# Attention ahead of two expert layers: queries split four heads at a time, sinks and payload in another order

**Profiler page.** One profiled execution on the slowest core, in us unless ns is written; L12 is line 12 of the kernel. 1 busy time (PEld: TensorE's weight loads), 2 busy tenths in 40 slices (PEclk: granted clock), 3 DMA queues, 4 the chain that ended last, 5 costly groups with the idle time before them and its releaser, 6 DMA issues. The chain is left out here.

```text
span 1081.5 us, 23681 instructions
## 1 busy us (share of the span) xinstructions
PE 999.1 (92%) x5772; PEld 837.5 (77%) x5773; DVE 523.5 (48%) x1535; ACT 503.3 (47%) x1260; POOL 273.4 (25%) x359
## 2 busy tenths in 40 slices
PE   6999989998569999999999999949999999999996
PEld 4888978887458888888888888737888888888884
DVE  4888788887646543456362663564211132111132
ACT  5777777786515532445353552515222243222242
POOL 3334443443631111121131111111111122111121
PEclk6999999999789999999999999979999999999998
DMA  5334343446047241155142551027411124111110
GB/s 195 143 136 169 140 167 119 148 154 214 35 171 291 83 149 40 42 184 172 53 157 74 181 187 40 30 78 266 148 49 39 39 85 158 39 48 40 39 39 3
DMA packets 45123, 122.88 MB, mean 114 GB/s; under 512 B 6060, under 2 KB 6940, under 8 KB 42016
## 3 DMA queue, kind: packets, MB, share of 16 engines
q1 hardware_dynamic: 36064, 99.44, 26.9%
q0 software_dynamic: 8880, 22.43, 5.9%
q10 hardware_dynamic: 144, 0.60, 0.2%
HBM read 98.86 MB, written 25.46 MB: 115 GB/s over the span
## 5 line engine op out<-in xcount | busy, mean ns | idle before, releaser
L892 PE MATMUL h_ps<-slots,xhi 128*128 (+1 forms) x440 | 181.1, 412 | 5.2 <-DVE xlo L1044 4.8
L892 PE MATMUL y_ps<-slots,hThi 128*128 x440 | 180.8, 411 | 3.9 <-DVE hTlo L1100 3.9
L894 PE MATMUL y_ps<-slots,hTlo 128*128 x440 | 174.2, 396 | 0.0
L893 PE MATMUL y_ps<-slots,hThi 128*128 x440 | 173.9, 395 | 0.0
L893 PE MATMUL h_ps<-slots,xhi 128*128 (+1 forms) x440 | 173.7, 395 | 0.0
L894 PE MATMUL h_ps<-slots,xlo 128*128 (+1 forms) x440 | 173.3, 394 | 0.0
L1100 DVE TENSOR_TENSOR hTlo<-hT_ps,hThi 128x512 fp32r<-128x512 f32 x110 | 70.8, 685 | 181.5 <-ACT hThi L1023 181.5
L1044 DVE TENSOR_TENSOR xlo<-x_ps,xhi 128x512 fp32r<-128x512 f32 x57 | 39.3, 690 | 240.0 <-ACT xhi L998 239.8
L992 ACT ACTIVATE hid<-h_ps 128x512 f32<-128x512 f32 x110 | 65.9, 599 | 192.0 <-PE h_ps L894 192.0
L1018 ACT ACTIVATE yrow<-y_ps,paybuf 128x512 f32<-128x512 f32 x55 | 37.9, 688 | 216.4 <-PE y_ps L894 216.4
L346 PE MATMUL attn_out<-values,probsT 128*128 128x64 f32 x704 | 97.2, 280 | 20.4 <-DVE xrow L558 9.0
(11 more groups left out here) (176 smaller groups left out, 1701.7 us busy)
## 6 DMA issues: line engine op xcount, KB each, us to landing
staging<-in_w SPq DMA_DIRECT2D x48, 1024.0 KB, 6.5
raw<-in_qk SPq DMA_DIRECT2D x24, 1040.0 KB, 4.9
xin<-bucket SPq DMA_DIRECT2D x57, 256.0 KB, 2.7
values<-in_v SPq DMA_DIRECT2D x24, 256.0 KB, 5.0
bucket<-zeros POOLq DMA_DIRECT2D x10, 264.0 KB, 2.3
bucket<-zeros SPq DMA_DIRECT2D x6, 264.0 KB, 2.2
paybuf<-bucket POOLq DMA_DIRECT2D x55, 8.0 KB, 2.1
consts<-in_consts ACTq DMA_DIRECT2D x1, 584.0 KB, 6.9
```

The source lines that it names most:

```text
L892: pe.matmul(out, lhs_hi[:, c, :], hi, start=(start and k == 0), stop=False, skip_group_check=True)
L893: pe.matmul(out, lhs_hi[:, c, :], lo, start=False, stop=False, skip_group_check=True)
L894: mm = pe.matmul(out, lhs_lo[:, c, :], hi, start=False, stop=(stop and k == len(chunks) - 1), skip_group_check=True)
```

**Starting point.**

| what | value |
|---|---|
| median of 3 runs | 1081.7 us (1079.13 to 1087.68) |
| the profiled execution | 1083.08 us |
| its span in the trace | 1081.5 us |
| TensorE matmul busy | 999.1 us, 92% of the span |
| VectorE busy | 523.5 us, 48% |
| ScalarE busy | 503.3 us, 47% |
| GpSimd busy | 273.4 us, 25% |
| 120 to 140 us: TensorE, VectorE, ScalarE, GpSimd busy, of 20 us | 18.65, 16.15, 15.41, 8.39 us |
| 160 to 180 us: the same | 18.53, 16.60, 14.96, 8.37 us |

**Task.**

```python
def _attn_ref(q, k, v, n_sink, window):          # q, k, v: 4 x 8 x 768 x 64; n_sink 4, window 128
    scores = scale * np.matmul(q, k.transpose(0, 1, 3, 2))
    keep = is_sink | in_window                   # pos < 4, or 0 <= query - key < 128
    scores = np.where(keep, scores, -1000000000.0)
    scores = scores - np.max(scores, axis=-1, keepdims=True)
    a = np.exp(scores)
    a = a / (np.sum(a, axis=-1, keepdims=True) + 1e-09)
    return np.matmul(a, v).astype(np.float32)

def reference(**kwargs):
    attn_out = _attn_ref(**attn_kwargs)
    x = attn_out.transpose(0, 2, 1, 3).reshape(B * S, H * D)      # 3072 rows of 512
    x = _moe_ref(x=x, **moe_kwargs)              # top-1 of 8 experts, 512 -> 1024 -> 512, relu
    return _moe2_ref(x=x, **moe2_kwargs)         # the same with a bias by modality
```

**Modification.** ScalarE and VectorE split the queries of four heads in one operation, in every second step; the keys are still rounded and subtracted two heads at a time. `QUAD` is 4. GpSimd gathers the sinks' probabilities of a block ahead of the key subtraction of that step. TensorE's wait for `sink_ready` moves from before the products of the block's last pair to the sink product behind them. VectorE copies the payload before it waits for `attn_out` and normalises.

```diff
--- before.py
+++ after.py
@@ -30,6 +30,8 @@
 NBLK = S // P
 PAIRS = H // 2
 STEPS = NBLK * PAIRS
+QUAD = H // 2
+QSTEPS = STEPS // 2
 BAND = NSINK + P
 KEYS = P + NSINK + P
 SIDE = P + NSINK
@@ -219,10 +221,10 @@
 
         return i if (c == 1) == (i % 2 == 1 or i == 0) else i - 1
 
-    def parts(j):
+    def parts(j, count):
 
         i, k, g = of(j)
-        heads = slice(2 * k, 2 * k + 2)
+        heads = slice(2 * k, 2 * k + count)
         both = raw[:, g % 2, :]
         return ((both[:, 0:H * P].rearrange("p (h n) -> p h n", h=H)[:, heads, :], q_parts[:, g % 2, heads, :]),
                 (both[:, H * P:].rearrange("p (h n) -> p h n", h=H)[:, heads, :], k_hi[:, heads, g % 2, :]),
@@ -284,8 +286,9 @@
     def _(pe):
         def scores(s, b):
             i, k, g = of(s)
-            pe.wait_ge(q_split, b * STEPS + (s + 1))
             pe.wait_ge(k_split, b * STEPS + (s + 1))
+            if s % 2 == 0:
+                pe.wait_ge(q_split, b * STEPS + (s + 2))
             if has(b, s - 2):
                 pe.wait_ge(probs_ready, b * STEPS + (s - 1))
             lo = P if i == 0 else 0
@@ -338,8 +341,6 @@
                 pe.wait_ge(values_loaded[i], (b + g // NBLK) * 16 + 16)
             if k == 0 and has(b, 4 * g - 1):
                 pe.wait_ge(x_ready, b * NBLK + g)
-            if k == PAIRS - 1:
-                pe.wait_ge(sink_ready, b * NBLK + (g + 1))
             for hh in range(2):
                 h = 2 * k + hh
                 for c in range(1 if i == 0 else 0, 2):
@@ -351,6 +352,7 @@
             if k == PAIRS - 1:
                 if isinstance(b, int) and b == 0:
                     pe.wait_ge(vsink_split, 1)
+                pe.wait_ge(sink_ready, b * NBLK + (g + 1))
                 bb = b + g // NBLK
                 pe.matmul(o_ps[:, :], sinkT[:, :], vsink[:, bass.ds(bb, 1), :].rearrange("p a n -> p (a n)"),
                           start=False, stop=True, skip_group_check=True).then_inc(out_ready, 1)
@@ -413,14 +415,16 @@
         act.dma_start(dram["consts_sb"][:, 0:FIRST_CONST], dram["consts"][:, 0:FIRST_CONST])\
            .then_inc(dram["const_loaded"][0], 16)
 
-        def round_parts(j, b):
+        def round_keys(j, b):
             i, k, g = of(j)
             if k == 0:
                 act.wait_ge(raw_loaded[g % 2], b * (NBLK // 2 * 16) + (g // 2 + 1) * 16)
-
-            (q, q_hi), (keys, keys_hi), _ = parts(j)
+            _, (keys, keys_hi), _ = parts(j, 2)
+            nc.scalar.copy(keys_hi, keys).then_inc(k_rounded, 1)
+
+        def round_quad(j, b):
+            (q, q_hi), _, _ = parts(j, QUAD)
             nc.scalar.activation(q_hi, q, ACT.Copy, scale=SCALE).then_inc(q_rounded, 1)
-            nc.scalar.copy(keys_hi, keys).then_inc(k_rounded, 1)
 
         def exps(s, b):
             i, k, g = of(s)
@@ -452,8 +456,10 @@
                 out_T(s - 1, b)
             if has(b, s):
                 exps(s, b)
+            if s % 2 == 1 and has(b, s + 3):
+                round_quad(s + 3, b)
             if has(b, s + 4):
-                round_parts(s + 4, b)
+                round_keys(s + 4, b)
             if isinstance(b, int) and b == 0 and s == 2:
                 act.wait_ge(vsink_loaded, 16 * H)
                 for rows in (low, mid):
@@ -481,8 +487,10 @@
             if piece is not None:
                 stream.split_hi(nc, act, 0, 0, piece)
 
-        for j in range(PAIRS):
-            round_parts(j, 0)
+        for j in range(0, PAIRS, 2):
+            round_keys(j, 0)
+            round_keys(j + 1, 0)
+            round_quad(j, 0)
         walk(act, step)
 
     @block.vector
@@ -513,11 +521,11 @@
             dve.wait_ge(dve_own, 4)
 
         def split_q(j, b):
-            (q, q_hi), _, _ = parts(j)
+            (q, q_hi), _, _ = parts(j, QUAD)
             lower = slice(DH, P)
-            dve.wait_ge(q_rounded, b * STEPS + (j + 1))
+            dve.wait_ge(q_rounded, b * QSTEPS + (j // 2 + 1))
             nc.vector.scalar_tensor_tensor(out=q_hi[lower], in0=q[lower], scalar=SCALE, in1=q_hi[lower].bitcast(F32),
-                                           op0=ALU.mult, op1=ALU.subtract).then_inc(q_split, 1)
+                                           op0=ALU.mult, op1=ALU.subtract).then_inc(q_split, 2)
 
         def highest(s, b):
             i, k, g = of(s)
@@ -546,17 +554,17 @@
             nc.vector.reciprocal(rsum[:, :], denom[:, :]).then_inc(norm_own, 1)
 
         def normalise(g, b):
+            if has(b, 4 * (g - 2)):
+
+                dve.wait_ge(scattered[g % 2], b * 16 * (NBLK // 2) + 16 * (g // 2))
+            tile = b * NBLK + g
+            nc.vector.tensor_copy(xrow[:, g % 2, D:ROW],
+                                  pay[:, bass.ds(tile, 1), :].rearrange("p a w -> p (a w)"))
             dve.wait_ge(norm_own, b * 2 * NBLK + (2 * g + 2))
             dve.wait_ge(out_ready, b * NBLK + (g + 1))
-            if has(b, 4 * (g - 2)):
-
-                dve.wait_ge(scattered[g % 2], b * 16 * (NBLK // 2) + 16 * (g // 2))
             nc.vector.tensor_tensor(xrow[:, g % 2, 0:D].rearrange("p (h d) -> p h d", h=H),
                                     o_ps[:, :].rearrange("p (h d) -> p h d", h=H),
-                                    rsum[:, :].unsqueeze(2).broadcast_to([P, H, DH]), ALU.mult)
-            tile = b * NBLK + g
-            nc.vector.tensor_copy(xrow[:, g % 2, D:ROW],
-                                  pay[:, bass.ds(tile, 1), :].rearrange("p a w -> p (a w)")).then_inc(x_ready, 1)
+                                    rsum[:, :].unsqueeze(2).broadcast_to([P, H, DH]), ALU.mult).then_inc(x_ready, 1)
 
         def choose(g, b):
             dve.wait_ge(logits_out, b * NBLK + (g + 1))
@@ -575,8 +583,8 @@
                 highest(s, b)
             if s % 4 == 1 and has(b, s - 2):
                 normalise((s - 2) // 4, b)
-            if has(b, s + 3):
-                split_q(s + 3, b)
+            if s % 2 == 0 and has(b, s + 2):
+                split_q(s + 2, b)
             if has(b, s - 1):
                 out_T(s - 1, b)
             if s % 4 == 0 and has(b, s - 1):
@@ -596,8 +604,7 @@
                 first_used(nc, dve, dram["first_own"][0], cst, carry, dram["firstf"][0], dram["first"][0], score, score1,
                            dram["first_known"][0])
 
-        for j in range(3):
-            split_q(j, 0)
+        split_q(0, 0)
         dve.wait_ge(dram["const_loaded"][0], 16)
         nc.vector.tensor_copy(identb[:, :], ident)
         nc.vector.tensor_copy(masks[:, :, :].rearrange("p a n -> p (a n)"), cst("masks")).then_inc(setup, 1)
@@ -630,16 +637,16 @@
                                   .broadcast_to([P, 3, H, NSINK])).then_inc(sink_gathered, 1)
 
         def split_k(j, b):
-            _, (keys, keys_hi), keys_lo = parts(j)
+            _, (keys, keys_hi), keys_lo = parts(j, 2)
             pool.wait_ge(k_rounded, b * STEPS + (j + 1))
             pool.sem_inc(pool_steps, 1)
             nc.gpsimd.tensor_tensor(keys_lo, keys, keys_hi.bitcast(F32), ALU.subtract).then_inc(k_split, 1)
 
         def step(s, b):
+            if s % 4 == 3 and has(b, s):
+                gather_sinks((s - 3) // 4, b)
             if has(b, s + 3):
                 split_k(s + 3, b)
-            if s % 4 == 3 and has(b, s):
-                gather_sinks((s - 3) // 4, b)
             if s % 4 == 2 and has(b, s - 7):
                 scatter((s - 7) // 4, b)
             piece = first_piece(s, b)
```

**Estimate beforehand.** Only TensorE's waits in attention could be won, with VectorE's unbroken run up to the row giving most back: 0.1 us a block, 2.5 us over 24 blocks, off 1081.5 us. Predicted 1079 us, range 1072 to 1086.

**Outcome.** The edit cost 1.5% of the run time.

The changed kernel took 1101.94 us (median of 4 runs, 1098.87 to 1104.4) where the kernel before took 1083.62 us beside it: a ratio of 1.0148, 95% interval 1.0111 to 1.0185. It is slower: the ratio, which stands for fast runs beside each other, makes it about 16 us, the two medians lie 18.3 us apart.

The account below looks back on a forecast made before the run.

Parts of the forecast that it names:

- The prediction's sum: Attention, per block: of 0.33 us for the sink wait about 0.2 us is given back at the row, leaving 0.1 us.
- the longer split before the chain: VectorE, step before the critical chain: 0.70 instead of 0.42 us, which may start the chain 0.1 us later.
- the strongest way to slower: Attention: the longer VectorE operation delays the chain by 0.3 us in each block, which gives 1089 us.
- earlier key rounding: ScalarE rounds keys earlier, so GpSimd's subtraction may touch the 0.77 us expert choice less; no gain in time stated.
- The sink wait vanished: TensorE, attention: moved behind eight products taking 1.08 us, the 0.45 us sink wait should vanish; 6.7 us between 40 and 260 us.
- most of the gain was given back: TensorE reaches its 0.43 us wait for the row earlier and waits longer: about 0.2 of 0.33 us a block lost again.
- The 2.5 us that the sum kept as a gain: Attention: the 0.1 us a block left after the give-back at the row, 2.5 us over 24 blocks.
- The payload's place: VectorE: payload copied first moves 0.16 us ahead of the product, but VectorE is busy either way, so the row is no sooner.

**Why the prediction was wrong.**

The forecast was 1079 us, no change to speak of; measured were 1101.94 against 1083.62 us, ratio 1.0148.

**The main cause.** The change puts GpSimd's gathering of the sinks ahead of its key subtraction, and so the subtraction beside VectorE's splits (the operation that makes the queries' rounding remainder), in the chain from a block's last scores to its normalised row. There GpSimd and VectorE hold each other up. With that order alone put back the changed kernel took 0.9989 of the time before, the whole loss. The four-head split of that step takes 0.96 to 1.38 us, mostly 1.01 to 1.03 us, where it takes 0.69 us alone, and an operation of the expert choice about 0.5 us where it takes 0.22 us. A full block takes 11.41 us, with the order put back 10.97 us, and with the subtraction cut to 8 of 132 columns 10.78 us. With that cut the changed kernel and the kernel before ran at 0.9924 and 0.9917 of the time before, no difference clear of the noise of about 0.0034.

The profiled runs give the shares. Attention took 15.4 us more from its first to its 24th block. The cut of the subtraction takes 13.2 us off it in the changed kernel and 7.7 us in the kernel before, so the collisions alone account for about 5.5 us of the 15.4. Falls of TensorE's clock take about 5 us (below), and the split's own length about 4 us (0.17 us a block).

**The step that failed first.** The prediction's sum had no term at all for gathering the sinks ahead of the subtraction, without a reason given. It was the part that mattered: made alone it gave 1.0094. GpSimd had used its wait for the block's last exponentials to do one subtraction. With the gathering first it idles there (13.3 us between 40 and 260 us) and then does two subtractions in a row, 1.9 us, when VectorE wants to split the queries.

**The step that was mis-sized.** It allowed the longer split before the chain 0.1 us a block, and 0.3 us as the strongest way to slower, with 1089 us. That way was the right place, but priced by the split's own length (0.70 instead of 0.42 us) and not by what stood beside it. The own length cost 0.17 us a block (10.78 against 10.61 us with the subtraction cut short), not far from the 0.1 us; the four-head split alone gave 1.0034. Held by the subtraction it cost another 0.32 us.

**The gain that did not come.** It said that earlier key rounding would let the subtraction touch the expert choice less. It did touch the one-hot less (270 ns in the mean instead of 465 ns), but moved onto the operation before it (427 ns instead of 217 ns): 0.70 us for both instead of 0.68 us.

**What held.** The sink wait vanished, and most of the gain was given back, as forecast: with that wait moved alone, 6.7 us of waits went, the wait for the row rose from 4.7 to 7.9 us, a wait of 2.6 us for the expert's one-hot came, and the time stayed (1.0008, 0.9985 to 1.0030). The 2.5 us that the sum kept as a gain did not show. The payload's place alone showed nothing (1.0006). But together these two gave 1.0071. The trace puts it down to collisions: in nine of 20 blocks, against two in the kernel before, both a split and the one-hot are held, in one that I looked at by a subtraction that starts 50 ns ahead of the split. A sum of parts was the wrong tool here: their effects do not add, and the kernel before already lost time to the same collisions: two waits that hold GpSimd's subtraction back took it to 0.9884, with nothing left out.

**TensorE's clock took a share.** In the profiled run the granted clock fell to 0.50 (1.2 of 2.4 GHz) twice for about 10 us between 60 and 260 us, which the profiled run before did not. Both came at the first block of a batch. The first one, in slices of 2 us of the changed kernel (us, then busy time of PE, PEld, DVE, ACT, POOL, the granted clock, DMA share, GB/s):

```profile
84.00:86.00 2.00, 1.32 (x13) 1.18 (x12) 1.91 (x4) 1.27 (x6) 1.61 (x3) 1.00 0.00 0
86.00:88.00 2.00, 1.44 (x13) 1.06 (x12) 1.83 (x9) 0.37 (x1) 0.52 (x1) 1.00 0.65 175
88.00:90.00 2.00, 1.81 (x12) 1.70 (x13) 1.63 (x5) 1.91 (x9) 0.10 (x1) 0.75 0.97 407
90.00:92.00 2.00, 2.00 (x12) 1.94 (x11) 1.49 (x9) 1.60 (x7) 0.82 (x1) 0.50 0.21 82
```

and the kernel before at the same time:

```profile
84.00:86.00 2.00, 1.94 (x18) 1.57 (x17) 1.86 (x8) 0.93 (x4) 0.74 (x1) 1.00 0.82 233
86.00:88.00 2.00, 1.71 (x17) 1.58 (x15) 1.88 (x6) 2.00 (x11) 0.58 (x1) 1.00 0.95 393
```

TensorE was busy 2.76 of 4 us before the fall, and 3.65 of 4 us in the kernel before. The two affected blocks took 12.90 and 13.08 us, the third of their kind, without a fall, 10.50 us: 5.0 of the 15.4 us that attention lost. The unprofiled runs point the same way: the granted clock, averaged over an execution, was 0.952 to 0.961 in the changed kernel's four runs, 0.965 in the mean of ten with the subtraction cut short, and 0.966 to 0.967 in the kernel before. That the added waits bring on the fall is argued from this; no run isolates it. It can't be the main cause, because with the gathering alone moved ahead the profiled run held the full clock from 60 to 260 us, and that run still took 1093.84 us against a median of 1081.53 us before.

**What stays open.** Which alignment a block falls into: the trace of the kernel before has blocks of 10.6, 11.0, 11.3 and 11.6 us, and no run predicts which. That may also be why its median moved between 1081.5 and 1090.2 us from one group of runs to another, which no run shows.

**What to carry to other kernels.**

Where GpSimd and VectorE both work from SBUF, look at the timeline for who starts first, before any reordering of either queue; a group whose mean lies above its minimum (0.49 against 0.42 us for the split in the kernel before) already shows that it is being held. Keep GpSimd's long operations beside VectorE's reads of PSUM, by a wait on VectorE's last critical operation: two such waits took 1.2% off the kernel before. It is no sure remedy: in the changed kernel three and four such waits left it at 1.0084 and 1.0047, because each moved the subtraction onto another operation of VectorE. And an engine that idles behind a new first instruction pays for it when the work it had done in that gap comes later, all at once.

**What the runs showed of the hardware that was not expected.**

- An operation of 0.17 us (the sums, 128x8) waits 0.50 us beside a subtraction, and one of 0.23 us waits 0.58 us: what counts is the rest of the other engine's instruction, not the own length. The held time was mostly 0.13 to 0.20 us less than that rest: a split that came 0.05 us behind the start of a 0.75 us subtraction was held for 0.56 us, one that came 0.27 us behind for 0.32 us. The subtraction in turn stretches from 0.75 to 0.98 us when the 0.42 us split starts 0.04 us ahead of it, and to 0.93 us beside the 0.69 us split.
- Not only operations with two SBUF inputs are held: the payload copy (0.39 instead of 0.17 us) and the sums' and the one-hot's operations have one tensor input each. The Trainium skill says in the same section, "Who interferes with whom" of SBUF — State Buffer, that a `copy` and a `tensor_scalar` can enter a two-port mode and then contend with GpSimd; the rows of these operations agree. The difference of the sinks' part, with one input in PSUM, took 0.28 us in every trace, beside a subtraction or not.
- GpSimd's issue of the scatter (about 1.1 us) lay beside a 0.42 us split in most blocks of the kernel before without lengthening it.
